# Attention scores in strips of 32 rows, and the turned-back mix in the mix's own PSUM banks

**Profiler page.** How to read it: one execution, slowest core, us unless ns; L and a number is a source line. 1 busy time by engine, 2 the same in 40 slices (tenths; PEclk the granted TensorE clock), 3 DMA queues, 4 the chain that set the end, 5 groups by cost and what they waited for, 6 DMA issues and landing times.

```text
span 387.0 us, 8491 instructions
## 1 busy us (share of the span) xinstructions
PE 370.0 (96%) x2978; PEld 318.8 (82%) x2978; DVE 252.1 (65%) x798; ACT 202.2 (52%) x535; POOL 145.1 (37%) x192
## 2 busy tenths in 40 slices
PE   7999999998999998999999999999999999999990
PEld 6787778876877677989989989988989998989980
DVE  6788677799978763767966547556777775542120
ACT  2978878887777612664635424444637644411100
POOL 7558989945643342423042043034033240011011
PEclk9999999999999999999999999999999999999996
DMA  8999999999851111687687365664776666001001
GB/s 163 202 320 204 226 227 232 256 257 218 187 85 56 55 29 56 205 256 257 197 268 229 117 200 179 171 180 169 241 257 232 191 221 209 2 28 45 3 25 51
DMA packets 81326, 64.90 MB, mean 168 GB/s; under 512 B 63982, under 2 KB 63982, under 8 KB 81264
## 3 DMA queue, kind: packets, MB, share of 16 engines
q1 hardware_dynamic: 73600, 52.19, 51.0%
q0 software_dynamic: 3840, 11.03, 8.6%
q10 hardware_dynamic: 3824, 0.80, 1.2%
HBM read 54.56 MB, written 11.02 MB: 169 GB/s over the span
## 4 chain that ended last, share of the span: by engine, by line
PE 78%; POOL 10%; DVE 5%; issue 2%; DMA 2%; ACT 1%; SPq 1%; DVEq 0%; POOLq 0%
PE ps L1485 59%; PE ps L1343 4%; PE ps L1316 4%; POOL weights_sb L617 4%; PE ps L1354 3%; PE ps L1282 2%; PE ps L1478 2%; PE ps L1324 2%; DMA q_rows<-in_q 2%; POOL probsT L624 2%; POOL v_step L605 2%; POOL weights_sb L616 2%; DVE ps L907 1%; DVE probs L920 1%; PE ps L1400 0%
## 5 line engine op out<-in xcount | busy, mean ns | idle before, releaser
L1485 PE MATMUL ps<-weights_sb,hiddenT 128*128 128x512 f32 x480 | 118.5, 393 | 0.0
L1485 PE MATMUL ps<-rowsT_hi,weights_sb 128*128 128x256 f32 (+2 forms) x512 | 115.0, 303 | 1.0 <-DVE rowsT_lo L1163 1.0
L1485 PEld LDWEIGHTS ps<-weights_sb,hiddenT 128*128 128x128 f32 x480 | 87.6, 188 | 16.6 <-DVE hiddenT L1182 0.2
L857 ACT ACTIVATE hiddenT<-ps 128x384 fp32r<-128x384 f32 (+1 forms) x64 | 30.6, 478 | 111.8 <-PE ps L1485 111.6
L1485 PEld LDWEIGHTS ps<-rowsT_hi,weights_sb 128*128 128x128 f32 x512 | 85.8, 188 | 2.6 <-issue 1.4
L1190 DVE TENSOR_TENSOR weights_sb<-raw,weights_sb 128x1024 fp32r<-128x1024 f32 x56 | 68.4, 1222 | 17.1 <-ACT weights_sb L845 16.9
L1485 PE MATMUL ps<-rowsT_lo,weights_sb 128*128 128x256 f32 (+2 forms) x256 | 76.7, 300 | 0.0
L1182 DVE SCALAR_TENSOR_TENSOR hiddenT<-ps,hiddenT 128x384 fp32r<-128x384 f32 (+1 forms) x64 | 34.5, 539 | 56.0 <-ACT hiddenT L857 55.8
L845 ACT ACTIVATE weights_sb<-raw 128x1024 fp32r<-128x1024 f32 x56 | 58.9, 1052 | 0.0
L682 POOL DMA_INDIRECT gathered<-x_rows,src_row x21 | 23.1, 1098 | 91.9 <-DVE weight_now L1176 87.3
L743 ACT ACTIVATE probs<-probs,mins 128x128 f32<-128x128 f32 x144 | 55.6, 392 | 0.6 <-DVE mins L920 0.4
(11 more groups left out here) (175 smaller groups left out, 489.0 us busy)
## 6 DMA issues: line engine op xcount, KB each, us to landing
raw<-in_moe_w SPq DMA_DIRECT2D x64, 512.0 KB, 4.7
q_rows<-in_q SPq DMA_DIRECT2D x16, 256.0 KB, 5.9
v_rows<-in_v SPq DMA_DIRECT2D x16, 256.0 KB, 5.4
x_rows<-x_sb SPq DMA_DIRECT2D x16, 256.0 KB, 4.9
k_rows<-in_k SPq DMA_DIRECT2D x14, 256.0 KB, 6.3
k_rows<-in_k ACTq DMA_DIRECT2D x2, 256.0 KB, 7.0
v_rows<-in_v SPq DMA_DIRECT2D x4, 128.0 KB, 5.8
v_front<-in_v SPq DMA_DIRECT2D x4, 128.0 KB, 6.2
```

The lines of the kernel that those rows point to most:

```text
L857: nc.scalar.activation(hiddenT[0][c % RINGED][:, 0:P * size], hiddenT_ps(c, P * size), ACT.Relu).then_inc(hiddenT_hi, 1)
L1485: ins = te.matmul(dst, left[a], right[c], start=first and n == 0, stop=last and n == 2)
```

**Old kernel.**

| what | value |
|---|---|
| median of 3 runs | 388.97 us (388.69 to 389.12) |
| the profiled execution's own time | 388.75 us |
| its span | 387.0 us |
| granted TensorE clock, mean | 0.992 |
| PE busy | 370.0 us (96%) |
| DVE busy | 252.1 us (65%) |
| ACT busy | 202.2 us (52%) |
| POOL busy | 145.1 us (37%) |
| PE idle before the turn-back (L1354) | 2.6 us, released by DVE L920 |

**Computes.**

```python
rel = pos[:, None] - pos[None, :]
mask = (rel >= 0) & (rel < 128)
scores = scale * q @ k.T - slope[h] * abs(rel)      # -1e9 where mask is false
attn = softmax(scores)
x = (attn @ v), heads side by side                   # 2304 x 512
expert, gate = argmax and top probability of softmax(x @ w_gate)
out[i] = gate[i] * (relu(x[i] @ w1[expert]) @ w2[expert])
```

**Modification.** Scores of a full unit are made in four strips of 32 rows, each against 160 keys. The turned-back mix moves out of the score banks into banks 5 and 6, beside the mix, in two places by parity. The turn-back no longer waits for DVE's bias; the scores of kk+2 wait for DVE's bias of step kk, and the mix of kk waits for DVE's reading of the turned-back mix of kk-1.

```diff
+    STRIP = 32
...
-        early_ranks_ps = lambda n: ps[:, 6, 2 * P:2 * P + E * (GROUPS[n][1] - GROUPS[n][0])]
+        early_ranks_ps = lambda n: ps[:, 6, P + 2 * PAIR:P + 2 * PAIR + E * (GROUPS[n][1] - GROUPS[n][0])]
...
-        back_ps = lambda par: ps[:, 2 * par, 0:2 * PAIR].rearrange("p (c n) -> p c n", c=2)
+        back_ps = lambda par: ps[:, 5:7, P + PAIR * par:P + PAIR * (par + 1)]
...
-        first_inverse_ps = ps[:, 6, 2 * P:2 * P + 1]
+        first_inverse_ps = ps[:, 6, P + 2 * PAIR:P + 2 * PAIR + 1]
...
-                halves = 2 if i > 0 and (b > 0 or i > 2) else 1
+                strips = P // STRIP if i > 0 and (b > 0 or i > 2) else 1
                 for n in range(2):
-                    for half in range(halves):
-
-                        rows = slice(HALF * half, HALF * half + HALF) if halves == 2 else slice(0, P)
-                        first = max(P - earlier[i], HALF * half)
-                        last = P + HALF + HALF * half if halves == 2 else 2 * P
+                    for strip in range(strips):
+
+                        rows = slice(P // strips * strip, P // strips * (strip + 1))
+                        first = max(P - earlier[i], rows.start)
+                        last = P + rows.stop
...
             def turn_back(b, kk):
...
-                pe.wait_ge(biased, min(b * 2 * STEPS + 2 * (kk + 2) + 1, SPANS * 2 * STEPS))
                 pe.wait_ge(mixT_ready, b * STEPS + kk + 1)
...
+                    if last and kk in (4, FIRST_INVERTED, FIRST_ROUTED[1] + 4):
+                        pe.wait_ge(back_kept, b * STEPS + kk)
...
                     if not (last and kk + 2 >= STEPS):
-                        if not first or kk >= 2:
-                            pe.wait_ge(back_kept, b * STEPS + kk - 1)
+                        pe.wait_ge(biased, b * 2 * STEPS + 2 * kk + 2)
                         score(b + (kk + 2) // STEPS, (kk + 2) % STEPS)
...
+                    pe.wait_ge(back_kept, b * STEPS + kk)
                     mix(b, kk)
```

More of the change, by code:

```diff
@@ L1317, in score @@
                                             qT[part, u % 2, h // 2, rows], keys, start=True, stop=True)
-                            if n == 1 and half == halves - 1:
+                            if n == 1 and strip == strips - 1:
                                 ins.then_inc(scored, 1)
```

**Forecast.** TensorE, almost without gaps in attention (12 to 131 us), was taken as the bound, so new waits lengthen the kernel one for one. Losses of 2.7, 2.1 and about 1 make 5.8 us, less perhaps 1.5: 393.3 us, range 389.6 to 396.5.

**Outcome.** New time over old: 1.0223, so slower.

The kernel takes 397.49 us (median of 4 runs, 396.53 to 399.08) against 389.01 us before: a ratio of 1.0223 with a 95% interval of 1.0197 to 1.0248, 8.5 us slower. The profiled execution is the slowest of the four, 399.08 us with a span of 397.3 us, so its stretches add up to more than the median's loss.

A forecast was written before the change was run, and what follows sets the result against it.

The forecast's parts named there:

- the strips: Score matmuls of a step: at best 5/6 of the streaming left, an estimated gain of 0.1 us a step.
- a pair of steps: An even and an odd step together, after 69 us: a loss of 0.3 us.
- the mix's wait: Before each mix in attention: TensorE waits until DVE has read the turned-back mix of the same step.
- an odd step's mix: DVE first copies turned keys and inverts sums, ending at 78.29 us; the mix began at 77.86, 0.4 us too late.
- the mix behind routing at 91.56 us: DVE has routing work between and ends at 93.72 us, so the turn-back comes 1.0 us later.
- The first place with routing: Turn-back near 95.85 instead of 94.85 us, a loss of 1.0 us.
- Odd steps: Counted within some 9 pairs of steps after 69 us, losing 0.3 us each, 2.7 us.
- routing places: Three places where DVE has routing work: 0.7 us more lost at each, 2.1 us.
- the slower pairs: Pairs of steps before 69 us, where GpSimd sets the pace and hides part: a loss of about 1 us.
- catching up: TensorE being later lets DVE catch up, which gives back perhaps 1.5 us of the 5.8 us.
- its even steps: DVE ends reading at 102.94 us, the mix began at 103.12: at most 0.1 us won, counted in the pairs.
- The removed wait: Wait for DVE's bias taken out of the turn-back, which it held once for 1.11 us.

**Why the prediction had the direction right and the size wrong.**

**The main cause.** The mix now stands behind DVE. Each mix of TensorE waits until DVE has read the turned-back mix of the same step, and DVE reads it late: in odd steps after copying the turned keys (0.60 us on the chain) and inverting the sums, in three places after routing sums. This wait added alone to the kernel before, one line, takes it from 389.28 to 394.39 us. With the same wait before three rounds of routing counts as well it takes 396.03 us, as much as the whole move of the turned-back mix does without the strips (395.95 us). The whole change takes 397.49 us. Putting DVE's reading ahead of its key copy, in the changed kernel, brings it to 393.35 us.

**The miss in one sum.** The forecast was 393.3 us, with a range of 389.6 to 396.5. Of the 4.2 us that are missing, the waits before the counts, which the sum left out, are 1.6 to 2.0 us, and the strips, which it booked as a gain of up to 0.1 us a pair of steps, about 0.9 in all, and which lost 1.5 us when they stood alone, are 2.4. The parts measured one by one, 5.1, 1.6 to 2.0 and 1.5 us, add up to 8.2 to 8.6 us against the 8.5 of the whole.

**Right: where the loss would come from.** The prediction named the mix's wait, and said that an odd step's mix comes 0.4 us late and that the mix behind routing at 91.56 us would wait until past 93.72 us. With the wait alone that mix began at 94.83 us after standing 2.13 us. In an odd step ahead of it, the mix went from 77.86 to 78.94 us, 1.08 us later, of which 0.65 had been lost at the start of the kernel and 0.43 from 65 us on. Four odd steps that turn a k lost 0.28, 0.18, 0.34 and 0.42 us, on average the 0.3 us that the sum had for a pair of steps. The first place with routing was priced at 1.0 us (its own terms give 0.9: 93.72, 1.02 and 1.03 us end at 95.77, not 95.85) and cost 0.76.

**Right in sum for this term, in part by luck.** Odd steps, routing places and the slower pairs were put at 5.8 us, less 1.5 us because a later TensorE lets DVE catch up, 4.3 us in all, or 5.2 without the gain from the strips. The term measured 5.1 us. The 1.5 us of catching up was a guess without a row; what gave time back is that TensorE's standing for DVE's bias, 2.6 us before, is nothing with the mix's wait alone, though that wait is still in the program. About 1 us was put in the stretch where GpSimd sets the pace. The wait alone cost 0.1 us there (mixes 0.64 us late at 27 us and 0.76 us late at 69 us). The 0.64 us came ahead of it: 0.32 were there at the first mix, before any such wait, because the first q landed later in that run, and 0.28 are a stand in the second step, behind DVE's key copy and sums. The last steps, without a turn of q or k, were counted like the others and lost more: with the wait alone the mixes at 133.21, 136.29 and 139.40 us came 3.93, 4.55 and 5.02 us late. So the total is right while two of its places are not.

**Wrong: a term was left out.** The change also makes TensorE wait for DVE's reading before the three rounds of routing counts. That wait stood in the diff and not in the sum. There TensorE goes straight from the turn-back into the counts, so not even the scores lie between to hide DVE's 0.6 us. In the trace of the change it stands 0.69, 0.69 and 0.72 us there, 2.1 us in all. In the time these waits cost 1.6 us (396.03 less 394.39), or 2.0 us against the runs of the kernel before made beside each. It is a little less than the standing because in the middle round, without them, the mix behind the counts stands 0.79 us for another reading of DVE.

**Wrong: the strips were booked as a small gain.** The prediction estimated 0.1 us a step, if twice as many instructions issue as fast, and put at most that into its even steps. The score group did shrink, from 0.81 to 0.70 us on the chain. The kernel with strips alone still took 390.81 us against 389.28. In its profiled run, 392.50 us, TensorE stood still three times inside groups that wait for nothing, 3.7 us in all, the longest 1.99 us. The kernel before cut along the keys, with the same number of matmuls on tiles of the old width, took 390.44 us against 388.90 and has such gaps at two of the same matmuls, 2.0 us in a run of 391.90. So the narrow tiles aren't needed for them, and the number of matmuls is the likeliest source. In the whole change one gap of 0.80 us is left in the trace. That instructions arrive late there is argued, not shown: these groups have no wait inside, and at each of the six gaps a 16 KB packet of kind instruction ended 1.2 to 1.6 us before TensorE went on, but most such packets bring no gap. It stays open what made these late.

**The removed wait gave back nothing that can be seen.** The prediction counted one stand of 1.11 us for DVE's bias; the trace before has three, 2.6 us. They are gone in the change, but they are gone as well in the kernel before with the mix's wait added, and in that with both new waits, though the old wait is still in both: a step whose turn-back stood behind DVE now has its mix behind DVE instead. The move of the banks with all its waits (ratio 1.0159) and the two new waits alone in the old banks (1.0183) have intervals that overlap.

**A follow-on: the clock.** In the profiled run of the change the granted clock fell to 0.54 and 0.52, near 1.2 GHz instead of 2.4, after mixes that had stood some 2 us, and the scores after the first one took 1.36 instead of 0.70 us. The two spells cost this run, of 399.08 us, an estimated 3.0 us: 4.77 and 4.90 us from one mix to the next, where the kernel before with both waits took 3.35 and 3.36 for the same steps. Two other runs took 396.53 and 396.79 us. It is not the main cause: the mix's wait alone lost 4.3 us, and both waits alone 7.0 us, in profiled runs whose clock stayed 1.00 through all of attention. "TensorE: Matmul & The Clock Gate" of the Trainium skill, in its section on HAM oscillation, tells of a matmul kernel whose waits for DMA, longer than those here, bring the lower clock at every tile. The traces agree that standing can bring it, already after 2.25 us in the change (0.54), but not each time: with both waits alone and TensorE busy 0.13 and 1.73 of 2 us in the same stretch, the clock was 1.00.

**Why the wait can't simply go.** The mix and the turned-back mix now lie in the same two PSUM banks. "PSUM — Partial Sum Buffer" of the Trainium skill, under PSUM bank collisions, says that TensorE writing and VectorE reading in one bank and quadrant at once is an error whatever the addresses, and tells authors to guard by bank. No run here shows it: a mix without its wait in the shared banks wasn't tried. The cure that was run is to make what it waits for come earlier.

**What to carry to other kernels.**

Placing two tensors in one PSUM bank couples their engines: before doing it, read on the trace when the slower engine ends its reading in every kind of step, the ones with side work above all, and take the difference to the next write as the price. If the coupling stays, put the reading first in that engine's order; here that alone gave back 4.1 of 8.5 us. A wait that ends before the new one may be free already, so removing it need not pay. Go through every wait that a diff adds, those before rare side jobs too, and price each. Cutting a matmul group into twice as many instructions can lose more than the streaming saves, even when the group itself gets shorter (0.81 to 0.70 us, and yet 1.5 us slower as a whole).

**What the runs showed of the hardware that was not expected.**

- Eight tiles of 64 rows by 32 columns do run together: 32 matmul records of up to 160 columns end in 0.70 us on the chain, where 16 records of up to 192 on tiles of 64 by 64 took 0.81 us. With only as many at once as on the wider tiles they would take some 1.35 us, an estimate (twice 0.81, times 160/192). The ratio is 0.86 where the streaming alone would give 160/192 = 0.83. "TensorEngine Tiling (Array Packing)" of the Trainium skill lists 64×32 as eight tiles under Available Configurations; the trace agrees.
- With 448 matmul records more, TensorE stood 0.36 to 1.99 us inside groups without a wait: three times with strips, twice with keys cut, once in the change, the longest while the DMA engines were full (a share of 1.10 from 77 to 81 us with strips; 0.88 from 100 to 104 us with keys cut). The time of these two kernels scattered more than that of the kernel before in the same series: 388.42 to 392.56 us against 388.37 to 390.20, and 389.18 to 393.92 against 388.08 to 391.50.
- The granted clock does not follow one standstill of 2 us reliably: 0.54 after it in the change, 1.00 after nearly the same in the kernel with both waits alone.
